# Feed-forward layer with seven half-size products per block (Strassen's scheme), 512-token blocks and two passes over the hidden features

## The diff under test

The feed-forward layer now takes blocks of 4 token tiles (512 tokens), and goes over all 9 blocks twice, each time with half of the hidden features. Its first product is cut into halves on all three sides: a unit is 256 features by 512 tokens over 512 channels, and takes seven products of 128 features by 256 tokens over 256 channels in place of eight (72 units). GpSimd makes the sums of weight quarters (`combine_c1`), VectorE the sums of token quarters (`combine`), and both are split into high and low parts (`item_step`, `w_ch1`, `low_c1`). ScalarE copies each round of products out of the banks (`e1` to `e4`), VectorE adds them up (`uu`, `cc`, `c21`), and the rectified parts are split from there. In the first pass u = x + low-rank term is made per tile (`lr`), turned (`turn_u`), and u and the seven items of a block go to HBM, from where the second pass reads them; the outputs of the first pass are stored as partial sums and added in the second. The second pass overwrites the weights of the first, one unit behind its last use. `z` is made only for the four pairs.

```diff
+NT = PAIRS * T
+NB = NT // 4
+UNITS = 2 * 4 * NB
+NW = 2 * P
+ITEMS = 7
 ARENA = 212000
 EPS_LN = 1e-6
 EPS_SM = 1e-9
...
+B11, T2, T3, B22, B21, T1, T4 = range(ITEMS)
+A11, A12, A22, S3, S1, S2, S4 = range(ITEMS)
+Z_BLOCKS = {0: 1, 2: 2, 4: 3}
...
+def pe_slot(k):
+
+    s, b = k % 4, k // 4
+    extra = {}
+
+    def at(place, step, a):
+        extra.setdefault(place, []).append((step, a))
+
+    nxt = prepared(k)
+    if nxt is not None and s < 2:
+        t = 4 * nxt + 2 * s
+        at("r1", "lr", t)
+        at("r3", "turn_u", t)
+        at("b", "lr", t + 1)
+        at("c", "turn_u", t + 1)
+    z = Z_BLOCKS.get(b)
+    if z:
+        for place, n in {0: [("c", 0)], 1: [("r1", 1), ("c", 2)], 2: [("r1", 3), ("b", 4)], 3: [("r1", 5), ("a", 6), ("c", 7)]}[s]:
+            at(place, "z", (z, n))
+    if s == 0 and b - 1 in Z_BLOCKS:
+        at("r1", "z", (Z_BLOCKS[b - 1], T - 1))
     steps = []
-    if g6 == 0:
-        steps.append(("ch1", (g6, 0)))
-    for f in range(FC):
-        if g6 % NG == NG - 1 and f < T:
-            steps.append(("zsplit", (g6 // NG + 1, f)))
-        if f + 1 < FC:
-            steps.append(("ch1", (g6, f + 1)))
-        elif g6 + 1 < 2 * NG:
-            steps.append(("ch1", (g6 + 1, 0)))
-        if g6 % NG == NG - 1 and 0 < f <= T:
-            steps.append(("z", (g6 // NG + 1, f - 1)))
-        if 10 < f < 11 + KC:
-            steps.append(("ut", (g6 + 1, f - 11)))
-        steps.append(("ch2", (g6, f)))
-    steps.append(("out", g6))
+    for place in ("r1", "a", "r3", "b", "r2", "c", "r4", "d"):
+        if place[0] == "r" and k < UNITS:
+            steps.append((place, k))
+        elif place[0] != "r" and k > 0:
+            steps.append((place, k - 1))
+        steps += extra.get(place, [])
     return steps
+
+
...
+    late = k - UNITS // 2
+    if -2 <= late < 2:
+        extra[1].append(("w_ch1", late + 6))
+    if -1 <= late < 3:
+        extra[0].append(("w_ch2", late + 5))
+    steps = []
+    if k > 0:
+        steps += [("h21", k - 1), ("hcc", k - 1)]
+    steps += extra[0]
+    if k < UNITS:
+        for n, step in enumerate(("e1", "e3", "e2", "e4")):
+            steps.append((step, k))
+            if step == "e2":
+                steps.append(("h11", k))
+            steps += extra[n + 1]
+    return steps
+
+
+    steps = []
+    if 0 < k <= UNITS:
+        steps += [("c21", k - 1), ("l21", k - 1)]
+    steps += early
+    if 0 < k <= UNITS:
+        steps.append(("lcc", k - 1))
+    steps += before
+    if k < UNITS:
+        steps += [("uu", k), ("l11", k), ("cc", k)]
+    return steps + after
...
-        c1_h = put("c1_h", [P, KC, DFF], F32R, place["wi_h"])
-        c1_l = put("c1_l", [P, KC, DFF], F32R, end["c1_h"])
-        c1_raw = put("c1_raw", [P, KC, DFF], F32, place["c1_l"])
-        z_sb = put("z_sb", [P, 2, DM], F32R, end["c1_l"])
+        c1w = put("c1w", [P, 4, 2, ITEMS, 2, P], F32R, place["wi_h"])
+        c1w_raw = put("c1w_raw", [P, 4, 2, ITEMS, 2, P], F32, place["wi_h"])
+        z_sb = put("z_sb", [P, 2, 2, DM], F32R, end["c1w"])
         assert end["z_sb"] <= end["xT"]
-        c2 = put("c2", [P, FC, 2, DM], F32R, place["stack"])
-        c2_raw = put("c2_raw", [P, FC, 2, DM], F32, place["stack"])
-        assert FC // 2 * 4 * 2 * DM <= place["vg_h"] - place["stack"]
-        xg = put("xg", [P, 2, GT, DM], F32, place["ws_h"])
-        ug = put("ug", [P, 2, 2, KC, GN], F32R, end["xg"])
-        assert end["xg"] + 4 * 2 * KC * GN <= place["wo_h"]
-        hid_h = put("hid_h", [P, 2, GN], F32R, end["ug"])
-        hid_l = put("hid_l", [P, 2, GN], F32R, end["hid_h"])
-        o_sb = [put("o_sb0", [P, DM], F32, end["hid_l"]), put("o_sb1", [P, DM], F32, end["hid_l"] + 4 * DM),
-                put("o_sb2", [P, DM], F32, end["c2"])]
-        assert end["o_sb1"] <= end["y_sb"] and end["o_sb2"] <= end["vg_l"]
+        c2 = put("c2", [P, 8, 2, DM], F32R, end["z_sb"])
+        c2_raw = put("c2_raw", [P, 8, 2, DM], F32, end["z_sb"])
+        u_items = put("u_items", [P, 10, 2, 2, NW], F32R, end["c2"])
+        assert place["u_items"] + 16 * NW <= place["vg_h"] and end["u_items"] <= place["ws_h"]
+        raw = put("raw", [P, KC, 2 * NW], F32, place["ws_h"])
+        partial = put("partial", [P, 4, DM], F32, place["ws_h"])
+        t1_sb = put("t1_sb", [P, 2, NW], F32, end["raw"])
+        t2_sb = put("t2_sb", [P, 2, NW], F32, end["t1_sb"])
+        xu = put("xu", [P, 4, DM], F32, end["t2_sb"])
+        assert end["xu"] <= end["ws_l"]
+        hid = put("hid", [P, 2, 4, NW], F32R, end["xu"])
+        prods = put("prods", [P, 8, NW], F32, end["hid"])
+        o_sb = put("o_sb", [P, 4, DM], F32, end["prods"])
...
+            def load_c1(n):
+                u, first, second = n % 4, 8 * (n // 4) + n % 4, 8 * (n // 4) + n % 4 + 4
+                if n >= 4:
+                    sp.wait_ge(round_done, 4 * (UNITS // 2 - 4 + u) + 4)
+                w = c1w_raw[:, u, 1]
+                sp.dma_start(w[:, A11:A22].rearrange("p j c n -> p (j c) n"),
+                             w_c1[:, :, first * P:(first + 1) * P]).then_inc(c1_landed[u], 16)
+                sp.dma_start(w[:, S3], w_c1[:, 0:2, second * P:(second + 1) * P]).then_inc(c1_landed[u], 16)
+                sp.dma_start(w[:, A22], w_c1[:, 2:4, second * P:(second + 1) * P]).then_inc(c1_landed[u], 16)
+
...
+            def load_items(b):
...
+            def combine_c1(n):
+                w = c1w_raw[:, n % 4, 1]
+                pool.wait_ge(c1_landed[n % 4], 48 * (n // 4 + 1))
+                nc.gpsimd.tensor_tensor(w[:, S1], w[:, S3], w[:, A22], ALU.add).then_inc(c1_added, 1)
+                pool.wait_ge(c1_added, 4 * n + 1)
+                nc.gpsimd.tensor_tensor(w[:, S2], w[:, S1], w[:, A11], ALU.subtract).then_inc(c1_added, 1)
+                nc.gpsimd.tensor_tensor(w[:, S3], w[:, A11], w[:, S3], ALU.subtract).then_inc(c1_added, 1)
+                pool.wait_ge(c1_added, 4 * n + 2)
+                nc.gpsimd.tensor_tensor(w[:, S4], w[:, A12], w[:, S2], ALU.subtract).then_inc(c1_added, 1)
+
+            def low_c1(n):
+                u = n % 4
+                pool.wait_ge(c1_rounded, n + 1)
+                for js in (slice(0, 4), slice(4, ITEMS)):
+                    last = nc.gpsimd.tensor_tensor(c1w[:, u, 1, js], c1w_raw[:, u, 1, js], c1w[:, u, 0, js], ALU.subtract)
+                last.then_inc(c1_ready, 1)
+
...
+            combine_c1(0)
+            combine_c1(1)
+            low_c1(0)
+            combine_c1(2)
+            low_c1(1)
+            combine_c1(3)
+            low_c1(2)
+            low_c1(3)
+            for b in range(NB - 1):
+                for j in range(4):
+                    store_part(b, j)
+            for n in range(4, 8):
+                combine_c1(n)
+                low_c1(n)
+                if n == 5:
+                    for j in range(4):
+                        load_part(NB, j)
+            for j in range(4):
+                store_part(NB - 1, j)
...
+            def w_ch1(n):
+                u = n % 4
+                act.wait_ge(c1_added, 4 * n + 4)
+                for js in (slice(0, 4), slice(4, ITEMS)):
+                    last = nc.scalar.copy(c1w[:, u, 0, js], c1w_raw[:, u, 1, js])
+                last.then_inc(c1_rounded, 1)
+
...
+            def item_step(b, e):
+                if b == 0 and e != B11:
+                    act.wait_ge(y_done, T * PAIRS)
+                if e in (B11, T2, B21):
+                    if e == B11:
+                        act.wait_ge(turned_out, 4 * b + 4)
+                    if b >= 2:
+                        act.wait_ge(round_done, 16 * (b - 1))
+                        act.wait_ge(item_stored[e], 16 * (b - 1))
+                elif b >= 1:
+                    act.wait_ge(round_done, 16 * b - 4 + {T3: 2, B22: 2, T1: 3, T4: 4}[e])
+                    act.wait_ge(item_stored[e], 16 * b)
+                if e in (T1, T2, T3, T4):
+                    act.wait_ge(combined, 4 * b + [T1, T2, T3, T4].index(e) + 1)
+                nc.scalar.copy(item(b, e)[:, 0], source(e)).then_inc(item_hi, 1)
+
...
+                    if step == "h21":
+                        act.wait_ge(c21_done, a + 1)
+                        if a >= 1:
+                            act.wait_ge(ch2_done, 4 * (a - 1) + 2)
+                        nc.scalar.activation(hid[:, 0, 1], prods[:, 6], ACT.Relu).then_inc(h21_done, 1)
+                    elif step == "hcc":
+                        act.wait_ge(cc_done, a + 1)
+                        if a >= 1:
+                            act.wait_ge(ch2_done, 4 * (a - 1) + 4)
+                        nc.scalar.activation(hid[:, 0, 2:4], prods[:, 4:6], ACT.Relu).then_inc(hcc_done, 1)
+                    elif step == "h11":
+                        act.wait_ge(evicted, 4 * a + 3)
+                        if a >= 1:
+                            act.wait_ge(ch2_done, 4 * (a - 1) + 1)
+                        nc.scalar.copy(hid[:, 0, 0], prods[:, 2]).then_inc(h11_done, 1)
```

(302 more changed lines are left out.)

451 lines of the change are left out of this document (273 added, 178 removed).

## The computation

```python
def _moe2_ref(x, U, V, w_ch1, w_ch2):          # x: 8 x 576 x 512, w_ch1: 512 x 2048, w_ch2: 2048 x 512, rank 32
    xt = x.transpose(0, 2, 1)
    h = xt @ U @ V
    u = x + h.transpose(0, 2, 1)
    ch = np.maximum(u @ w_ch1, 0.0) @ w_ch2
    return (u + ch).astype(np.float32)

def reference(**kwargs):
    ...
    attn_out = _attn_ref(**attn_kwargs)         # attention in chunks of 64 tokens, 8 heads of 64
    ...
    x = _moe_ref(x=x, **moe_kwargs)             # gated layer: w_in, normalisation, w_spatial, gate, w_out
    return _moe2_ref(x=x, **moe2_kwargs)
```

## Where the time went without the edit

| | |
|---|---|
| median of 3 runs | 1391.02 us |
| profiled execution | 1391.43 us, its span 1389.6 us |
| granted TensorE clock | 0.997 of full speed |
| TensorE matmuls busy | 1356.7 us (98%), 9202 |
| VectorE busy | 497.5 us (36%) |
| ScalarE busy | 345.0 us (25%) |
| GpSimd busy | 132.9 us (10%) |
| data moved | 85.17 MB, mean 61 GB/s |
| chain that ended last | TensorE 90%, VectorE 3%, issue 1%, GpSimd 1% |
| TensorE busy in 600 to 660 us | 60.00 of 60 us |
| TensorE busy in 1330 to 1389.6 us | 53.30 of 59.6 us |

### Profiler output for the unedited kernel

The page is one execution under the profiler, slowest core; times in us unless marked ns, Lnnn a source line. Parts: engine busy times, 40 slices in busy tenths (PEclk is TensorE's granted clock), DMA queues, the critical chain, the costliest instruction groups (busy, mean ns, idle before and its releaser), DMA issues.

```text
span 1389.6 us, 22778 instructions
## 1 busy us (share of the span) xinstructions
PE 1356.7 (98%) x9202; PEld 1221.5 (88%) x9202; DVE 497.5 (36%) x863; ACT 345.0 (25%) x673; POOL 132.9 (10%) x127
## 2 busy tenths in 40 slices
PE   5899999999999999999999999999999999999998
PEld 4798889889988989999999999988999999999987
DVE  7949247733934451111322121322121322121322
ACT  4434333333333441111211111221111221111221
POOL 3302111210211235000000000000000000000000
PEclk9999999999999999999999999999999999999999
DMA  9224303420420442020201020201010111020111
GB/s 297 66 69 119 120 1 85 123 68 23 121 98 2 182 159 84 0 69 1 76 16 46 1 69 1 69 23 48 1 68 0 61 31 46 0 69 0 46 46 46
DMA packets 68628, 85.17 MB, mean 61 GB/s; under 512 B 41520, under 2 KB 41648, under 8 KB 67760
## 3 DMA queue, kind: packets, MB, share of 16 engines
q1 hardware_dynamic: 65648, 74.25, 17.1%
q0 software_dynamic: 2880, 9.44, 1.8%
HBM read 64.80 MB, written 18.87 MB: 60 GB/s over the span
## 4 chain that ended last, share of the span: by engine, by line
PE 90%; DVE 3%; issue 1%; POOL 1%; ACT 0%; DMA 0%; DVEq 0%; POOLq 0%
PE ps L799 28%; PE ps L801 27%; PE ps L800 27%; PE ps L958 1%; PE ps L841 1%; PE ps L816 1%; PE ps L954 1%; PE ps L826 1%; PE ps L942 1%; PE ps L941 1%; PE ps L965 1%; PE ps L901 0%; DVE vg_l L719 0%; PE ps L900 0%; POOL gt L458 0%
## 5 line engine op out<-in xcount | busy, mean ns | idle before, releaser
L774 DVE SCALAR_TENSOR_TENSOR hid_l<-ps,hid_h 128x384 fp32r<-128x384 f32 x192 | 107.1, 558 | 667.1 <-ACT hid_h L633 667.1
L633 ACT ACTIVATE hid_h<-ps 128x384 fp32r<-128x384 f32 x192 | 94.5, 492 | 705.2 <-PE ps L801 705.2
L799 PE MATMUL ps<-ug,c_h 128*128 128x384 f32 x768 | 258.8, 337 | 0.8 <-issue 0.8
L801 PE MATMUL ps<-ug,c_l 128*128 128x384 f32 x768 | 259.1, 337 | 0.0
L800 PE MATMUL ps<-ug,c_h 128*128 128x384 f32 x768 | 257.9, 336 | 0.0
L799 PE MATMUL ps<-c,hid_h 128*128 128x512 f32 x576 | 229.4, 398 | 0.0
L801 PE MATMUL ps<-c,hid_l 128*128 128x512 f32 x576 | 226.9, 394 | 0.0
L800 PE MATMUL ps<-c,hid_h 128*128 128x512 f32 x576 | 226.2, 393 | 0.0
L799 PEld LDWEIGHTS ps<-ug,c_h 128*128 128x128 f32 x768 | 144.3, 188 | 9.2 <-issue 1.2
L800 PEld LDWEIGHTS ps<-ug,c_h 128*128 128x128 f32 x768 | 144.2, 188 | 7.9
L801 PEld LDWEIGHTS ps<-ug,c_l 128*128 128x128 f32 x768 | 144.0, 188 | 0.0
(11 more groups left out here) (114 smaller groups left out, 1814.7 us busy)
## 6 DMA issues: line engine op xcount, KB each, us to landing
qk_in<-in_qkv SPq DMA_DIRECT2D x36, 512.0 KB, 3.9
zx_raw<-x SPq DMA_DIRECT2D x45, 256.0 KB, 2.7
xg<-x SPq DMA_DIRECT2D x14, 768.0 KB, 5.2
x<-y_sb POOLq DMA_DIRECT2D x36, 256.0 KB, 2.3
out<-o_sb SPq DMA_DIRECT2D x36, 256.0 KB, 2.1
c_raw<-in_w_c SPq DMA_DIRECT2D x8, 1024.0 KB, 6.5
v_in<-in_qkv SPq DMA_DIRECT2D x36, 128.0 KB, 2.6
v_in<-in_qkv SPq DMA_DIRECT2D x72, 64.0 KB, 2.8
```

What stands on the lines that cost most here:

```text
L633: nc.scalar.activation(hid_h[:, f % 2], ps[:, f % 2, 0:GN], ACT.Relu).then_inc(hid_hi, 1)
L774: nc.vector.scalar_tensor_tensor(out=hid_l[:, f % 2], in0=ps[:, f % 2, 0:GN], scalar=0.0, in1=hid_h[:, f % 2], op0=ALU.max, op1=ALU.subtra ...
L799: nc.tensor.matmul(outs, lh, rh, start=first, stop=False)
L801: return nc.tensor.matmul(outs, ll, rh, start=False, stop=last)
```

## Timing with the edit

New time over old: 0.9673, so faster.

The changed kernel takes 1345.67 us (median of 4 runs, 1345.19 to 1346.52) against 1391.31 us for the kernel before in the same comparison: a ratio of 0.9673, 95% interval 0.9656 to 0.969. That is 45.6 us less; 44 were forecast.

A forecast was written before the change was run, and what follows sets the result against it. The feed-forward layer was taken as bound by TensorE's streaming of columns. Savings of 42, 4 and 9 us (55), against charges of 4, 5 and 2 us, net about 44 us: 1347 us, range 1334 to 1366.

The forecast's parts named there:

- The price of a 256-column matmul: First feed-forward product: 0.120 us each by estimate, so 405 us of matmuls become 363, 42 us less, all on the path.
- That the new copies, sums and splits stay hidden: Feed-forward units: about 10.5 us of matmuls cover roughly 4 us each on ScalarE and VectorE, plus about 2.5 in the first pass.
- The way to a slower kernel: Feed-forward units: eviction, summing, rectifying and splitting outlast their matmuls, TensorE stalls about 0.9 us in each of 72; near 1402 us; slower 0.03.
- The low-rank matmuls dropped from the turning step: Low-rank products within ut: some 20,000 columns in about 100 matmuls go, saving 9 us by the same slope.
- The fifth run of z: The spare fifth run of z goes: 18 matmuls of 0.228 us, saving 4 us.
- The start: Start of the feed-forward layer: the items wait for the last y, a charge of 4 us.
- The seam of the two passes: Between the passes: in-order ScalarE may wait for GpSimd's sums of new weights ahead of its evictions, a charge of 5 us.
- The last unit: Last unit of the feed-forward layer: a charge of 2 us.
- the 55 charged: Savings by fewer matmuls: 42 us in the first product, 4 for z, 9 for low-rank products, together 55 us.

## Afterwards

### Why the prediction was right, and which of its steps missed

The kernel went from 1391.31 to 1345.67 us; 1347 had been predicted. The main cause is the one forecast: the feed-forward layer is bound by TensorE's matmuls, and its first product now streams seven eighths of the columns. Adding one product per unit back to the changed kernel (432 matmuls) took it to 1395.0 us, 49.3 us more and 3.8 us above the kernel before. All of the gain is thus the dropped product; the rest of the new layout costs slightly more than it saves. One of those costs is the narrower matmul: eight products would be 3456 x 0.120 = 415 us against 405 in pieces of 384 columns, about 9 us (an estimate).

- **The price of a 256-column matmul** had been read off the line through 288 and 512 columns as 0.120 us, and the trace after has 0.120 us between starts. From 2304 x 0.176 us to 3024 x 0.120 us is 42.6 us. The page "TensorE: Matmul & The Clock Gate" of the Trainium skill, section "Back-to-back issue gap", gives columns divided by 2.4 plus 2.5 ns for isolated matmuls; by it the 256-column one would take 109 ns, 11 less than the trace shows here, and the measured distance decides.
- **That the new copies, sums and splits stay hidden** held within the passes: TensorE was busy 100 of 100 us in the middle of both, with ScalarE and VectorE near half or below. The way to a slower kernel, a stall of 0.9 us in each of 72 units, did not occur; with eight products the added matmuls would have hidden behind such a stall, and they did not.
- **The low-rank matmuls dropped from the turning step** were under-sized: 9 us had been charged by their columns, and with them alone left out of the kernel before it took 1379.56 us, 11.65 less. The slope itself gives 9.7 us for 19,968 columns in 100 matmuls. Beyond that, a width cut into pieces costs more: three matmuls of 256, 64 and 64 columns take 0.26 us where the slope gives 0.20.
- **The fifth run of z** (the small product made once more than it was used) saves 18 matmuls of 512 columns, 4 us at 0.228 us between starts; no run tried it alone.
- **The start** had been put at 4 us, as a wait for the last tiles of the layer before. Here a step failed: the larger part of the wait has another cause. TensorE is idle for 7.8 us between 500 and 560 us, against 0.4 before the change, since VectorE's operations take up to three times as long while GpSimd splits weights. With that split cut to one of seven parts the kernel took 1339.74 us, 5.9 less. There 1.7 us of waiting for VectorE's items stay, which is nearer to what had been meant. The granted clock, 0.50 at 534 to 538 us, is a cost at the start that had not been charged at all.
- **The seam of the two passes** had been put at 5 us, through ScalarE waiting in order for GpSimd's weight sums ahead of its evictions. ScalarE waited there 3.8 us for a sum, as said, and 2.2 us for weights queued behind 3.7 MB of items, which had not been foreseen. TensorE is idle for 5.3 us, against 0.8 before. With those weights loaded ahead of the items, and GpSimd's eight loads issued one weight unit later, the kernel took 1341.28 us, 4.4 less. The gap behind the late weights went; the gap behind GpSimd's sums stayed, so the path that had been named is seen in the trace and not tested by a run.
- **The last unit** had been charged 2 us. The trace shows no gap there, and the time behind the last matmul is 2.3 us shorter than before.

The sum with these sizes: 42.6 + 4 + 11.65 us saved by fewer matmuls and 2.3 us at the end are 60.6 us. Extra idle time at the start (7.5) and at the seam (4.5) leaves 48.6, and the measured gain is 45.6. The remaining 3.0 us are of the size of the lowered clock at the two places: at 534 to 538 us it was 0.50, the lower level of 1.2 GHz, and between 533 and 538 us 18 matmuls of 256 columns started 0.213 us apart in place of 0.120, 1.7 us by themselves. No run isolates this share. So the close hit is in part luck. The savings by fewer matmuls came out 3 us above the 55 charged and the end 4 us better than charged, while the start and its clock took some 6 us more than the 4 charged (an estimate from its idle time and the slowed matmuls).

### What to carry to other kernels

Where TensorE is full, a scheme that trades products for sums on idle engines pays what its columns cost: take the price from the distance between starts at two widths, and check that the pieces stay on that line, as three matmuls of 256, 64 and 64 columns did not (0.26 us against 0.20). Its costs lie where the pipeline is empty, at the start and at seams: there, count what stands in an in-order queue ahead of the work that frees TensorE (here GpSimd's sums, and a load behind 3.7 MB of others). Keep GpSimd's long operations away from stretches in which TensorE waits for VectorE.

### What the runs showed of the hardware

VectorE's operations with two inputs in SBUF took longer beside GpSimd's. At the seam two operations of GpSimd's split (1024 and 768 elements) ran from 933.06 to 937.71 us, the first of them for 2.40 us, and VectorE's two operations beside them:

```profile
933.06 4.65 POOL L715 TENSOR_TENSOR c1w<-c1w_raw,c1w 128x1024 fp32r<-128x1024 f32 x2 [1.89 <-ACT c1w L857]
...
934.06 1.96 DVE L1136 TENSOR_TENSOR prods<-prods 128x512 f32<-128x512 f32 x1 [7.15 <-ACT prods L946]
935.94 2.06 DVE L1146 TENSOR_TENSOR hid<-prods,hid 128x256 fp32r<-128x256 f32 x1
```

They take 0.69 and 0.42 us otherwise. The first ended at 936.02 us, 0.6 us after GpSimd's first. The second, with half the elements, took as long as the first and ended at 938.00 us, 0.3 us after GpSimd's second. DMA traffic is not the reason: at 391 GB/s over 534 to 538 us, with GpSimd idle, a subtraction of 512 elements took 0.68 us:

```profile
535.48 0.68 DVE L1128 TENSOR_TENSOR u_items<-t_sb,u_items 128x512 fp32r<-128x512 f32 x1
```

The Trainium skill, page "SBUF — State Buffer", section "SBUF: two separate sides", says that VectorE and GpSimd share one pair of ports, held for the whole of an instruction; the ends of these operations agree with that.

A gap of 4.5 us in TensorE's work was followed by about 5 us at a granted clock of 0.50, in which a 256-column matmul took 0.213 us in place of 0.120. So a stall can cost more than its own length. How much more differs: with a product per unit added to the changed kernel, the same gap of 4.5 us left a mean clock of 0.94 over 500 to 560 us, against 0.91. In the changed kernel the clock was 0.80 over 960 to 965 us, behind a gap of 2.08 us; with the loads at the seam reordered a gap of 2.06 us at 967 us was followed by no fall (1.00 over 960 to 1000 us). The length of the gap alone does not tell these apart.
